# A linear-attention, routed-expert and ELU-FFN kernel: the attention stage with a compact state, scores one unit ahead and turns two ahead

**Trace summary.** One profiled execution on the slowest core, in us unless ns is written; L12 is line 12 of the kernel. 1 busy time (PEld: TensorE's weight loads), 2 busy tenths in 40 slices (PEclk: granted clock), 3 DMA queues, 4 the chain that ended last, 5 costly groups with the idle time before them and its releaser, 6 DMA issues.

```text
span 428.0 us, 9271 instructions
## 1 busy us (share of the span) xinstructions
PE 405.3 (95%) x3275; PEld 355.4 (83%) x3275; DVE 310.5 (73%) x585; ACT 223.1 (52%) x503; POOL 120.0 (28%) x131
## 2 busy tenths in 40 slices
PE   7678999999999979986999999999999999999997
PEld 6566889888888733524999999999999999999996
DVE  5799998989987674107999767676676767667672
ACT  2756665656666311607665554644555464455541
POOL 6777776766677000003751000000000000000000
PEclk9999999999999969999999999999999999999999
DMA  7997887878797977994000200100020010002002
GB/s 157 213 226 187 197 210 183 209 172 212 173 227 210 296 256 237 380 400 159 2 0 2 74 2 1 48 27 0 0 74 0 0 49 25 0 0 74 2 0 74
DMA packets 93751, 50.89 MB, mean 119 GB/s; under 512 B 76832, under 2 KB 90272, under 8 KB 93344
## 3 DMA queue, kind: packets, MB, share of 16 engines
q1 hardware_dynamic: 93728, 50.59, 41.9%
HBM read 45.86 MB, written 4.72 MB: 118 GB/s over the span
## 4 chain that ended last, share of the span: by engine, by line
PE 85%; DVE 6%; DMA 5%; issue 1%; POOL 1%; ACT 1%; SPq 0%; DVEq 0%; POOLq 0%
PE bank L706 16%; PE bank L708 16%; PE bank L707 16%; PE bank L512 6%; PE bank L520 5%; PE bank L665 5%; PE bank L546 5%; DMA w<-in_moe_w_dram 4%; PE bank L461 3%; PE bank L527 2%; PE bank L474 2%; PE bank L467 2%; PE bank L483 1%; PE bank L571 1%; PE bank L607 1%
## 5 line engine op out<-in xcount | busy, mean ns | idle before, releaser
L706 PE MATMUL bank<-w_out_hi,elu_hi 128*128 128x384 f32 x384 | 130.3, 339 | 1.1 <-DVE elu_lo L919 1.1
L708 PE MATMUL bank<-w_out_hi,elu_lo 128*128 128x384 f32 x384 | 129.8, 338 | 0.0
L707 PE MATMUL bank<-w_out_lo,elu_hi 128*128 128x384 f32 x384 | 129.8, 338 | 0.0
L1058 ACT ACTIVATE exp_h<-bank 128x512 f32<-128x512 f32 x96 | 57.6, 601 | 99.8 <-PE bank L665 99.8
L927 DVE SCALAR_TENSOR_TENSOR elu<-bank,neg_part 128x512 f32<-128x512 f32 x96 | 66.1, 689 | 56.3 <-ACT neg_part L1045 56.1
L957 ACT ACTIVATE scores<-ident,bonus 128x128 f32<-128x128 f32 x192 | 61.3, 392 | 29.7 <-DVE bonus L753 29.7
L706 PEld LDWEIGHTS bank<-w_out_hi,elu_hi 128*128 128x128 f32 x384 | 72.1, 188 | 3.7 <-DVE elu_lo L919 2.5
L707 PEld LDWEIGHTS bank<-w_out_lo,elu_hi 128*128 128x128 f32 x384 | 72.2, 188 | 3.2
L708 PEld LDWEIGHTS bank<-w_out_hi,elu_lo 128*128 128x128 f32 x384 | 72.1, 188 | 0.0
L919 DVE TENSOR_TENSOR elu_lo<-elu,elu_hi 128x512 fp32r<-128x512 f32 x96 | 66.3, 691 | 0.1
L1045 ACT ACTIVATE neg_part<-exp_h 128x512 f32<-128x512 f32 x96 | 60.0, 626 | 0.0
(11 more groups left out here) (127 smaller groups left out, 465.3 us busy)
## 6 DMA issues: line engine op xcount, KB each, us to landing
w_sb<-in_moe_w_dram SPq DMA_DIRECT2D x24, 512.0 KB, 3.5
w<-in_moe_w_dram SPq DMA_DIRECT2D x7, 1536.0 KB, 7.6
r_raw<-in_r_dram SPq DMA_DIRECT2D x24, 192.0 KB, 3.1
k_raw<-in_k_dram SPq DMA_DIRECT2D x24, 192.0 KB, 3.4
v_sb<-in_v_dram SPq DMA_DIRECT2D x24, 192.0 KB, 3.7
out_dram<-out_sb SPq DMA_DIRECT2D x24, 192.0 KB, 1.9
w_in_sb<-in_moe_w_in_dram SPq DMA_DIRECT2D x3, 1024.0 KB, 12.8
w_out_raw<-in_moe_w_out_dram SPq DMA_DIRECT2D x4, 768.0 KB, 18.3
```

What stands on the lines that cost most here:

```text
L706: pe.matmul(acc, hi, w_out_hi[:, f, :], start=(f == 0), stop=False)
L707: pe.matmul(acc, hi, w_out_lo[:, f, :], start=False, stop=False)
L708: m = pe.matmul(acc, lo, w_out_hi[:, f, :], start=False, stop=(f == KF2 - 1))
L1058: act.activation(exp_h[:, f % 2, :], banks[4 + f % RING][:, :], ACT.Exp).then_inc(exp_done, 1)
```

**Timings so far.**

| | before |
|---|---|
| median of 3 runs, us | 429.85 |
| profiled execution, span us | 428.0 |
| PE busy | 405.3 us (95%) |
| PEld busy | 355.4 us (83%) |
| DVE busy | 310.5 us (73%) |
| ACT busy | 223.1 us (52%) |
| POOL busy | 120.0 us (28%) |
| HBM read, written | 45.86 MB, 4.72 MB |
| chain that ended last | PE 85%, DVE 6%, DMA 5% |

**Computes.**

```python
B, H, S, D = 4, 8, 768, 48                  # r, k, v: (B, H, S, D); w, u: (H, D)
for t in range(S):                          # attention with a decaying 48x48 state for each head
    cur = einsum('bhd,bhe->bhde', u * k_t, v_t)
    y_t = einsum('bhd,bhde->bhe', r_t, state + cur)
    state = w[:, :, None] * state + einsum('bhd,bhe->bhde', k_t, v_t)
x = y as (3072 tokens, 384)
logits = x @ phi                            # (3072, 32): 8 experts x 4 slots
d = softmax(logits, axis=0); c = softmax(logits, axis=1)
slot_in = d.T @ x
slot_out[e] = relu(slot_in[e] @ w1[e]) @ w2[e]     # 384 -> 1024 -> 384, 8 experts
x = c @ slot_out
h = x @ w_in                                # 384 -> 2048
out = where(h > 0, h, exp(min(h, 0)) - 1) @ w_out  # 2048 -> 384
```

**Modification.** The state is kept as one 64x64 block for each head pair's half, and its product with r is made as eight matmuls on quarters of the array, in two banks of PSUM, so that y lies in two banks; the key-value product has 48 columns instead of 64, and the sum and the decay of the state are one VectorE instruction of all 128 partitions each instead of two of 64. TensorE makes the scores of the next unit in each step and turns r and k of the one after that. r, k and v have four input slots each. The logits come from products accumulated over the head pairs and one turn, without the `fold` matmuls, and the maximum of each slot's column is taken from the turned-over logits, chunk by chunk. The tables of powers are made by doubling instead of scans. The attention's loop over chunks is written out instead of looped. The memory plan differs: of w2, experts 0 and 1 are loaded at the end of the attention, 2 to 4 behind the slot inputs, 5 behind `h_done` 1 and 6 and 7 behind `h_done` 2, and w2 is laid out so that each partition reads one run of 12 KB. Tensor placements, semaphore declarations, the copies of the logits and other small parts are left out here.

```diff
-        r_raw = place("r_raw", [P, 2, H, D], F32)
-        k_raw = place("k_raw", [P, 2, H, D], F32)
+        chunk_top = place("chunk_top", [P, CHUNKS], F32)
+        top = place("top", [P, 1], F32)
+        top_row = place("top_row", [P, SLOTS], F32)
+        EARLY_AT = cursor[0]
+        r_raw = place("r_raw", [P, B, H, D], F32)
+        k_raw = place("k_raw", [P, B, H, D], F32)
...
+        state = place("state", [P, B, PAIRS, HP], F32)
+        state_sum = place("state_sum", [P, PAIRS, D], F32)
+        decay = place("decay", [P, PAIRS, D], F32)
...
+        psum = ctx.enter_context(nc.psum_tensor("psum", [P, 8, BANK], F32))
+        banks = [psum[:, i, :] for i in range(8)]
+        ps_rT = banks[0].rearrange("p (a t) -> p a t", a=PAIRS)
+        ps_kT = banks[1].rearrange("p (a t) -> p a t", a=PAIRS)
+        ps_A = [banks[i].rearrange("p (h t) -> p h t", h=4) for i in (2, 3)]
+        ps_y = psum[:, 4:6, :]
+        ps_kv = banks[6][:, 0:PAIRS * D].rearrange("p (a e) -> p a e", a=PAIRS)
+        ps_lT = banks[6][:, 2 * P:3 * P]
+        ps_l = banks[6][:, 3 * P:4 * P]
+        ps_x = banks[7].rearrange("p (a t) -> p a t", a=PAIRS)
+        ps_warm = banks[7][:, 0:P]
...
-        w2_dram = w2.rearrange("e (c p) f -> e p c f", p=P)
+        w2_dram = w2.rearrange("e (p c) f -> e p c f", p=P)
...
+        def attention(body):
+            for c in range(CHUNKS):
+                body(c, c == 0, c == CHUNKS - 1)
...
-            def load_rk(un, c, b):
-                i = b % 2
+            def load_rk(c, b):
                 tokens = bass.ds(c * P, P)
-                wait_for(sp, bonus_ready, 2 * un - 2)
-                sp.dma_start(r_raw[:, i], r_dram[b, tokens]).then_inc(rk_loaded[i], 16)
-                wait_for(sp, k_scaled, un - 1)
-                sp.dma_start(k_raw[:, i], k_dram[b, tokens]).then_inc(rk_loaded[i], 16)
+                sp.dma_start(r_raw[:, b], r_dram[b, tokens]).then_inc(rk_loaded[b], 16)
+                sp.dma_start(k_raw[:, b], k_dram[b, tokens]).then_inc(rk_loaded[b], 16)
+            def load_v(c, b):
+                sp.dma_start(v_sb[:, b, :, 0:D], v_dram[b, bass.ds(c * P, P)]).then_inc(v_loaded[b], 16)
+            def load_w1(un):
+                sp.dma_start(w1_sb[:, bass.ds(un, 1)], w1_dram[:, bass.ds(un, 1)]).then_inc(w1_loaded, 16)
             def load_chunk(c, first, last):
                 for b in range(B):
-                    un, i = c * B + b, b % 2
-                    if not (last and b == B - 1):
-                        load_rk(un + 1, c + (b + 1) // B, (b + 1) % B)
-                    wait_for(sp, y_done, un - 1)
-                    sp.dma_start(w1_sb[:, bass.ds(un, 1)], w1_dram[:, bass.ds(un, 1)]).then_inc(w1_loaded, 16)
-                    sp.dma_start(v_sb[:, i, :, 0:D], v_dram[b, bass.ds(c * P, P)]).then_inc(v_loaded[i], 16)
-                    if (first or last) and b < B - 1:
-                        n = FREE_ROW + b + (B - 1 if last else 0)
-                        sp.dma_start(w2_sb[3][:, n, :], w2_dram[3, :, n, :]).then_inc(w2_loaded[3], 16)
-                    if first and b == 0:
-                        for half in range(2):
-                            sp.dma_start(phi_sb[half * HP:half * HP + D], phi_rows[half]
-                                         ).then_inc(phi_loaded, 16)
+                    un = c * B + b
+                    load_w1(un)
+                    if not last:
+                        sp.wait_ge(bonus_ready, un + 1)
+                        sp.wait_ge(k_scaled, un + 1)
+                        load_rk(c + 1, b)
+                    if not (last and b >= 1):
+                        wait_for(sp, y_done, un)
+                        load_v(c + (b + B - 1) // B, (b + B - 1) % B)
             sp.wait_ge(cleared, 1)
             for half in range(2):
                 sp.dma_start(wcol[half * HP:half * HP + D, :], w_cols[half],
                              allow_slow_non_contiguous=True).then_inc(w_loaded, 16)
-            load_rk(0, 0, 0)
+            load_rk(0, 0)
             sp.dma_start(u_row[:, :, :].rearrange("p h d -> p (h d)"), u_flat.broadcast_to([P, DM])
                          ).then_inc(u_loaded, 16)
+            load_rk(0, 1)
             sp.wait_ge(cleared, 3)
-            chunks(sp, load_chunk)
+            load_v(0, 0)
+            load_rk(0, 2)
+            load_v(0, 1)
+            load_rk(0, 3)
+            load_v(0, 2)
+            for half in range(2):
+                for two in range(2):
+                    sp.dma_start(phi_sb[half * HP:half * HP + D, 2 * two:2 * two + 2], phi_rows[half, two]
+                                 ).then_inc(phi_loaded, 16)
+            attention(load_chunk)
...
-            sp.wait_ge(k_scaled, UNITS)
-            sp.wait_ge(bonus_ready, 2 * UNITS)
-            sp.wait_ge(state_ready, 2 * (UNITS - B))
+            sp.wait_ge(bonus_ready, UNITS)
+            sp.wait_ge(kv_done, UNITS - B)
+            sp.wait_ge(r_turned, UNITS)
+            sp.wait_ge(k_turned, UNITS)
             load_w2(0)
-            sp.wait_ge(x_turned, UNITS - 1)
-            for e in range(1, 3):
+            load_w2(1)
+            sp.wait_ge(pe_step, PE_SLOT_IN)
+            for e in range(2, 5):
                 load_w2(e)
-            sp.wait_ge(scores_ready, 2 * UNITS)
-            sp.dma_start(w2_sb[3][:, 0:FREE_ROW, :], w2_dram[3, :, 0:FREE_ROW, :]).then_inc(w2_loaded[3], 16)
-            sp.wait_ge(pe_step, PE_SLOT_IN)
-            load_w2(4)
             sp.wait_ge(h_done, 1)
-            for e in range(5, E):
+            load_w2(5)
+            sp.wait_ge(h_done, 2)
+            for e in range(6, E):
                 load_w2(e)
-            sp.wait_ge(h_done, 2)
             for c in range(KD):
                 sp.dma_start(w_in_sb[:, c, :], w_in_dram[:, c, :]).then_inc(w_in_loaded[c], 16)
+            sp.wait_ge(so_done, 1)
...
+            def attend(un, i):
+                pe.wait_ge(r_ready, un + 1)
+                pe.wait_ge(k_ready, un + 1)
+                wait_for(pe, scores_ready, 2 * un)
+                for a in range(PAIRS):
+                    for two in range(2):
+                        rows = slice(two * HP, two * HP + HP)
+                        m = pe.matmul(ps_A[two][:, a, :], k_pair[rows, i, a, :], r_pair[rows, i, a, :],
+                                      start=True, stop=True)
+                m.then_inc(A_done, 1)
+            def state_in(un, b, i, c):
+                wait_for(pe, yT_ready, un)
+                pe.wait_ge(state_ready, un - B + 1)
+                for a in range(PAIRS):
+                    for two in range(2):
+                        rows = slice(two * HP, two * HP + HP)
+                        e0 = (a % 2) * HP
+                        m = pe.matmul(ps_y[e0:e0 + HP, two, (a // 2) * P:(a // 2) * P + P], state[rows, b, a, :],
+                                      r_pair[rows, i, a, :], start=(a < 2), stop=False, skip_group_check=True)
+                m.then_inc(inter_done, 1)
+            def key_values(un, b, i, c):
+                pe.wait_ge(v_loaded[b], 16 * (c + 1))
+                wait_for(pe, state_summed, un)
+                for a in range(PAIRS):
+                    for two in range(2):
+                        h = 2 * a + two
+                        m = pe.matmul(ps_kv[two * HP:two * HP + HP, a, :], k_nat[:, i, h, :], v_sb[:, b, h, 0:D],
+                                      start=True, stop=True, skip_group_check=True)
+                m.then_inc(kv_done, 1)
+            def values(un, b, i, first):
+                pe.wait_ge(scores_ready, 2 * un + 2)
+                for two in range(2):
+                    for a in range(PAIRS):
+                        h, e0 = 2 * a + two, (a % 2) * HP
+                        m = pe.matmul(ps_y[e0:e0 + HP, two, (a // 2) * P:(a // 2) * P + P], v_sb[:, b, h, :],
+                                      scores[:, i, h, :], start=(first and a < 2), stop=(a >= 2), skip_group_check=True)
+                m.then_inc(y_done, 1)
...
-            def chunk_logit_parts(step, units):
-                cols = slice(units.start * P, units.stop * P)
-                pe.wait_ge(phi_loaded, 32)
-                wait_for(pe, logits_ready, step)
+            def chunk_logits_T(c):
                 for a in range(PAIRS):
-                    m = pe.matmul(ps_l[a * GW:(a + 1) * GW, cols], phi_sb[:, a, :], y_T[:, a, cols],
-                                  start=True, stop=True)
-                m.then_inc(logit_parts_done, 1)
-            def chunk_logits(step, units):
-                pe.wait_ge(const_set, 8)
-                pe.wait_ge(logit_parts_ready, step + 1)
-                for b in units:
-                    m = pe.matmul(ps_l[:, b * SLOTS:(b + 1) * SLOTS], logit_parts[:, b * P:(b + 1) * P],
-                                  fold[:, :], start=True, stop=True)
-                m.then_inc(logits_done, 1)
+                    for j in range(B):
```

(198 more changed lines are left out.)

233 lines of the change are left out of this document (102 added, 131 removed).

**Forecast.** The prediction took TensorE to set the attention's pace, with VectorE and the DMA close behind. Its sum was 429.85 - 15.3 - 2.5 - 0.5 + 1.3, about 412.8 us, range 405 to 421.

**Effect.** The kernel now needs 3.9% less time.

The kernel with the change took 413.16 us (median of 4 runs, 413.13 to 414.01), against 429.6 us before (428.91 to 430.73, on the same chip). The ratio is 0.9613, 95% interval 0.958 to 0.9645: faster by 3.9%. The profiled execution has a span of 410.8 us, against 428.0 us before.

A forecast was written before the change was run, and what follows sets the result against it.

The forecast's parts named there:

- the state product on array quarters: Attention, TensorE: state matmuls halve if four 64x64 quarters run together; 4.6 us a chunk is 1.15 a unit, 0.55 saved.
- narrower key-values and fewer logits matmuls: Attention, TensorE: key-values of 48 columns for 64, and one turn in place of the fold matmuls, may save 0.2 us more.
- VectorE loses about 1.2 us of work: Attention, VectorE: two half-height sums and two decays, 7.9 us a chunk, become one narrower one each; about 1.2 us a unit.
- the four slots: Start of the attention: four slots let unit 2 have its scores near 21 us, not 23.5, saving another 2.5 us.
- 15.3 us were forecast: Attention, 21 units: pace falls from 5.68 to 4.95 us a unit, just above the DMA's 4.6, saving 15.3 us.
- Looking ahead: Attention, TensorE: takes the waits for bonus and copies off TensorE; no size of its own given.
- tables and logits: Table and logits path: gives 0.5 us or so.
- The longer weight queue: Behind the slot inputs: six expert weights instead of four are loaded, costing about 1.3 us even with larger packets.
- The FFN: Half of the span: said to be unchanged.

**Why the time came out as predicted, and which steps did not.**

The prediction was 412.8 us (405 to 421), and 413.16 us was measured. The direction, the stretch where the gain lies and the total held. That the total came within 0.4 us is luck: several terms missed and cancelled each other, and the mechanism had VectorE's part wrong.

**The main cause.** The attention ends 17.4 us earlier in the trace (last values at 129.77 us, before at 147.17), and the kernel's span is 17.2 us shorter. Most of it is work that TensorE no longer has: in the attention it was busy for 136.65 us before and 121.72 us after, 14.9 us less, and its idle time fell from 10.5 to 8.1 us. TensorE sets the pace there before and after: a unit's seven groups of matmuls take 5.28 us before and 4.63 us after, one behind the other without a gap in the middle of the attention. With the logits of a chunk, 1.80 us before and 1.27 us after, four units make 22.92 and 19.79 us, and the traces have 22.93 and 19.77 us. Moving half of the w1 loads out of the attention lowered the DMA's share from 0.99 to 0.79 and left the end of the attention at 129.76 us, which rules out the DMA as what sets it. The attention's loop over chunks, now written out, cost TensorE nothing in the middle either: before, it was busy for all of the 99.11 us from 48.06 us to the last values, across the chunks' ends. Nor does VectorE set it before, where TensorE waits for nothing in the middle: with 48 columns in place of 64 in the old kernel, VectorE's sums fell from 412 to 345 ns and the kernel took 429.69 us, no less.

**Where the 0.65 us a unit come from.** The prediction took 0.55 us for the state product on array quarters; it took 0.49 us less (0.60 for 1.09). It took 0.2 us for narrower key-values and fewer logits matmuls; the key-value product gave 0.16 us (0.45 for 0.61), and the logits 0.13 us a unit, beside the 0.65. The reason named for the key-values was wrong. With 48 columns in the old kernel, in the old order, the product still took 0.60 us. In the chains a group takes about 0.15 us more when it follows one of another tile shape: key-values 0.60 behind the full-array state product and 0.45 behind the values, which have their 128x64 shape; the turn of r 0.59 behind the key-values, 0.44 behind another turn; the turn of x 0.59 behind the state product on quarters, and 0.44 in a run where that product was made on the full array again. The new order has one such step less. That it is the tile shape is read from these rows; the order alone was not changed in any run.

**VectorE was the condition for it.** The prediction saw that VectorE loses about 1.2 us of work a unit, but gave this no part in the time: in its sum the compact state counts on TensorE alone. This step failed. With the compact state on TensorE kept, and only the sum and the decay done as two half-height instructions again, the kernel took 433.01 us, 1.0048 of the kernel before (1.0027 to 1.0069): the whole gain was gone. With the 128x128 state and both parts undone it took 440.37 us, 1.0251 (1.0216 to 1.0285). In these runs a decay of 192 columns, both operands in SBUF, had a median of 1066 and 1048 ns, against 342 ns as one instruction in the changed kernel. In the run with the two halves alone, 19 of the 20 pairs of decays ended 0.21 to 0.23 us after a GpSimd instruction that they met. The sum, which reads one operand from PSUM, stayed at 346 ns. The Trainium skill, in "GPSIMD Engine Reference", section "Specifications", lists GpSimd's SBUF interfaces as shared with VectorE, with contention for VectorE instructions with two SBUF inputs; the traces agree, with 1066 ns against 342 ns. Behind the decay on VectorE stand x, the mask and k_pair, and TensorE's next scores wait for k_pair. As one instruction the decay mostly starts just before one of GpSimd's ends and is done 0.24 us after that end (62.42 to 62.76 us, where one ends at 62.52 and the next starts at 62.60). A second half, which comes behind that, meets the next one. So in the new order the gain needs both the shorter TensorE work and a decay that slips through, and this rests on timing: the first decay of the changed kernel started 0.66 us before GpSimd's end and took 0.88 us. That GpSimd is what holds the decay back is read from these ends; no run moved GpSimd's instructions away.

**The slots.** The prediction gave the four slots 2.5 us at the start. The scores of unit 2 (counted from 0), now made one step ahead, began at 22.13 us, 1.4 us earlier than before, but its values end at 30.14 us, and before they had ended by 29.70 us, when the next scores began (after, those next scores are done by then too): by the end of the values nothing was gained there. From 16.9 to about 20.2 us TensorE ran at a granted clock of half (1.2 GHz), after it had waited 2.0 us for k_nat; scores took 2.08 us there, not 1.09. What the slots are needed for is the steady pace: with two slots, and the loads ordered for that, the kernel took 442.23 and 446.94 us, 1.0333 of the kernel before (1.0257 to 1.0409), with loads of 4.2 to 6.0 us on the chain. That run changed the order of the loads too, so the slots' own share in it is not known. What was missing at the start came from the units behind it: from 29.70 us to the last values it was 117.5 us before, and from 30.14 us it is 99.6 us, 17.8 us less, where 15.3 us were forecast. The forecast took an average that includes the waits of the first units, 5.68 us, and put one pace, 4.95 us, in its place for all 21 units; it was 4.94 us in the middle of the attention but 4.74 us on average, since the last units have no key-values and no turns ahead. Both together were put at 17.8 us and came to 17.4.

**Looking ahead.** The prediction had it take waits off TensorE, without a price. In the middle of the attention there were none to take: from 48 us on TensorE was busy all the time before. Up to there it was idle for 10.5 us, and in the whole attention of the changed kernel for 8.1 us. How much of this difference of 2.5 us is due to the order, and whether the shorter TensorE work would have given its gain in the old order, is open: no run undid the looking ahead alone.

**Routing and slot inputs.** The prediction had 0.5 us for tables and logits. The stretch from the last values to the slot-input product lost 1.1 us, of which no run separates the parts. The product itself lost 1.9 us (4.10 for 6.04), by the clock: before, the granted clock was 0.80 from 149 to 151 us and 0.50 (1.2 GHz) from 151 to 157 us, with TensorE busy for 1.0 us of the first two of these and 0.6 us of the next two; after, it was 1.00 all through this stretch. The product has 386 columns now, not 385, and no run tells that apart, but the clock alone accounts for it: by an estimate, half speed from 153.1 to 157 us costs half of these 3.9 us, 1.95 us, and 6.04 less that is 4.09. No term of the prediction had this gain.

**The longer weight queue.** This is the term that was most mis-sized: 1.3 us were forecast, and it cost 5.0 us from the issue behind the slot inputs to the product of w_in. Six of the experts' w2 (9.4 MB) landed in 27.1 us (138.75 to 165.9), four had landed in 23.7 us (159.18 to 182.93; three of them were issued only at 166.77 us and later), which is 3.4 us. The other 1.6 us are the clock: TensorE waited 2.9 us for the last w2, and the granted clock was then 0.76, 0.50 and 0.89 in the three stretches of 2 us from 166 us on, so that a group of expert products took 4.30 us, before 2.77 us. With w_in loaded behind the last w2, the clock stayed at 1.00 and the kernel was the same, 0.9609 of the kernel before (0.9586 to 0.9632), since w_in then landed late. So this order of the loads is not what costs. That the volume is (the DMA's share was 0.98 to 1.00 before the last w2 landed) is argued; no run had less of it.

**The FFN** was called unchanged. It is 1.8 us shorter in the trace: its 1,152 products of w_out have a median of 334 ns each, before 337 and 338 ns. All five other runs built on the changed kernel show a median of 334 ns, and the run of the old one with 48 columns 337 and 338 ns. The code of these products is the same in all of them, their buffers lie elsewhere; whether that does it was not tested and stays open.

The errors of +3.7 us (weights) and -4.3 us (routing and its clock -2.5, FFN -1.8) cancel; neither the clock's gain nor the FFN's was foreseen, so the total was closer than its terms by luck.

**What to carry to other kernels.**

When an in-order TensorE has no gaps, sum its groups for one period: here 5.28 to 4.63 us, and the sum gave the measured pace to 0.02 us a chunk. Before you take work of another engine as free, follow what stands behind it on that engine to TensorE's next wait; an instruction that grows or splits can meet GpSimd and cost more than its own time. And looking ahead needs slots to match: with two slots in place of four the kernel was slower than the one before (1.0333). A gain that hangs on one instruction slipping in at the end of another is worth a check after each later change.

**What the runs showed that was not expected.**

- A VectorE decay of 64x192 elements with both operands in SBUF took 334 ns at the least and a median of 1066 ns in a run where nearly every pair of them ended 0.2 us after one of GpSimd's 1.00 us instructions; the sum with one PSUM operand stayed at 346 ns.
- Splitting one such instruction and its sum in two cost some 19 us over 20 units.
- A key-value product of eight matmuls took 0.60 us with 48 columns and 0.61 us with 64, and 0.45 us behind a group of its own tile shape.
- A wait of 2.9 us on TensorE for a load was followed by about 3.4 us at half clock (estimated from the granted clocks 0.76, 0.50 and 0.89), at the price of some 1.6 us; in the run with a wait of 2.4 us the clock stayed at 1.00.
- Before the slot-input product of the old kernel the granted clock fell to 0.80 and then 0.50 between 149 and 153 us, with no wait on TensorE over 1.3 us there.
